# Block summary attention, routed experts and a Mish MLP: side probabilities of two heads turned in one transpose, with the start of the attention put in another order

### Which function is being tuned?

```python
# q, k, v: (2, 8, 768, 64) float32; block, window = 32, 16
k_sum = k.reshape(B, H, nb, block, D).max(axis=3)
v_sum = v.reshape(B, H, nb, block, D).mean(axis=3)
scores_l = scale * np.matmul(q, k.transpose(0, 1, 3, 2))
mask_l = np.abs(pos[:, None] - pos[None, :]) < window
scores_s = scale * np.einsum('bhsd,bhnd->bhsn', q, k_sum) + np.log(block)
scores_all = np.concatenate([np.where(mask_l, scores_l, -1e9), scores_s], axis=-1)
a = np.exp(scores_all - np.max(scores_all, axis=-1, keepdims=True))
a = a / (np.sum(a, axis=-1, keepdims=True) + 1e-09)
x = np.matmul(a, np.concatenate([v, v_sum], axis=2))   # attention
...
e_idx = np.argmax(x @ w_gate + modality_bias[modality_id], axis=1)
out[mask] = gate_w[mask, None] * (np.maximum(x[mask] @ w1[e], 0.0) @ w2[e])
...
h = x @ w_in
g = h * np.tanh(np.where(h > 20.0, h, np.log1p(np.exp(np.minimum(h, 20.0)))))
return g @ w_out
```

### What was edited?

The key columns are kept in the order side, main, side (232 columns). A head of even number takes the last 184 of them (main, then side) and one of odd number the first 184 (side, then main). The exponentials of a pair of heads are written beside each other so that the two sides and 8 zero columns each fill 128 adjacent columns. One transpose turns both sides into the 128 partitions that the side values want, so two 128x128 transposes replace four of 128x64, and one copy by VectorE replaces two. The neighbouring columns of the keys and the block summaries are now written twice: GpSimd copies both sets of neighbours (four copies for each pair of tiles in place of two), ScalarE writes one set of summaries and GpSimd the other. At the start, ScalarE clears the side values of the second batch in place of GpSimd, the first masks are applied ahead of the odd means of the values, and ScalarE takes both halves' exponentials of tile 0 ahead of the copy of its main probabilities. GpSimd's building of the mask (cut below) follows the new columns and copies the side mask once.

```diff
@@ -67,7 +67,12 @@
     KB = 3
     NKT = N // (2 * P)
     assert NKT == B * KB and T == KB + 3
-    NXT, PRV, SUM = P, P + WINDOW, P + 2 * WINDOW
+    WIDE = KEYS + SIDE
+    MAIN, AFTER = SIDE, SIDE + P
+    NXT, PRV, SUM = 0, WINDOW, 2 * WINDOW
+    KEYS_OF = (slice(SIDE, WIDE), slice(0, KEYS))
+    PROBS_OF = (slice(0, KEYS), slice(P + HALF, P + HALF + KEYS))
+    MAIN_OF = (slice(0, P), slice(P + HALF + SIDE, P + HALF + KEYS))
     SCALE = float(D) ** -0.5
     DC = DM // P
     FC = F // P
@@ -120,15 +125,15 @@
             return sb(name, shape, dt, first)
 
         before_f = sa("before_f", [P, P])
-        keysT = sa("keysT", [P, NPAIR, G + 2, KEYS])
+        keysT = sa("keysT", [P, NPAIR, G + 2, WIDE])
         v_tile = sa("v_tile", [P, G, DM])
         v_side = sa("v_side", [P, G, NPAIR, P])
         k_raw = sa("k_raw", [P, KB, H, 2, D])
         q_raw = sa("q_raw", [P, DM])
         qT = sa("qT", [P, NPAIR, P])
-        mask = sa("mask", [P, 3, KEYS])
+        mask = sa("mask", [P, 3, WIDE])
         scores = sa("scores", [P, 2, HG, KEYS])
-        probs = sa("probs", [P, 2, HG * KEYS + HALF - SIDE])
+        probs = sa("probs", [P, 2, HG // 2, P + HALF + KEYS])
         pT_main = sa("pT_main", [P, HG, P])
         pT_side = sa("pT_side", [P, HG // 2, P])
         x_tile = sa("x_tile", [P, DM])
@@ -243,9 +248,14 @@
 
         def keep_keys(copy, odd, two, m, at):
 
-            dst = keysT[odd * D:(odd + 1) * D, :, 2 * m + 1:2 * m + 3, 0:P].rearrange("p c g (n two) -> p c g n two", two=2)
+            dst = keysT[odd * D:(odd + 1) * D, :, 2 * m + 1:2 * m + 3, MAIN:MAIN + P].rearrange("p c g (n two) -> p c g n two", two=2)
             src = bank[two * D:(two + 1) * D, at, :].rearrange("p (c g n) -> p c g n", c=NPAIR, g=2)
             return copy(dst[:, :, :, :, two], src)
+
+        def keep_sums(copy, at, b):
+
+            return copy(keysT[:, :, 1 + b * T:1 + (b + 1) * T, at + SUM:at + SIDE],
+                        sums[:, :, b * NSUM:(b + 1) * NSUM].unsqueeze(2).broadcast_to([P, NPAIR, T, NSUM]))
 
         def keep_means(copy, odd, b, at):
 
...
-            mv = mask[:, :, :]
+            mm = mask[:, :, MAIN:MAIN + P]
+            ms = mask[:, :, 0:SIDE]
             pool.wait_ge(s["masks_made"], 1)
-            g.affine_select(out=mv[:, :, 0:P], in_=mv[:, :, 0:P], compare_op=ALU.is_ge, fill=MASKED / SCALE,
+            g.affine_select(out=mm, in_=mm, compare_op=ALU.is_ge, fill=MASKED / SCALE,
...
+            pool.wait_ge(s["masks_made"], 8)
+            g.tensor_copy(mask[:, :, AFTER:WIDE], ms).then_inc(s["masks_made"], 1)
 
             for e in (0, T):
-                g.memset(keysT[:, :, e + 1, PRV:SUM], 0.0).then_inc(s["edge_zeroed"], 1)
-                g.memset(keysT[:, :, e + T, NXT:PRV], 0.0).then_inc(s["edge_zeroed"], 1)
+                for at in (0, AFTER):
+                    g.memset(keysT[:, :, e + 1, at + PRV:at + SUM], 0.0).then_inc(s["edge_zeroed"], 1)
+                    g.memset(keysT[:, :, e + T, at + NXT:at + PRV], 0.0).then_inc(s["edge_zeroed"], 1)
 
             mw = mean_w[:, :, :].rearrange("p t (a n) -> p t a n", a=2)[:, :, :, 2 * WINDOW:2 * WINDOW + NSUM]
             g.memset(mean_w[:, :, :], 0.0).then_inc(s["means_made"], 1)
@@ -430,15 +444,16 @@
                 hi = 2 * m + 3 if m % KB == KB - 1 else 2 * m + 4
                 pool.wait_ge(s["kT_copied"], 2 * m + 2)
                 pool.wait_ge(s["kT_copied_dve"], 2 * m + 2)
-                g.tensor_copy(keysT[:, :, lo:2 * m + 2, NXT:PRV], keysT[:, :, lo + 1:2 * m + 3, 0:WINDOW]).then_inc(s["sides_copied"], 1)
-                g.tensor_copy(keysT[:, :, 2 * m + 2:hi, PRV:SUM], keysT[:, :, 2 * m + 1:hi - 1, P - WINDOW:P]).then_inc(s["sides_copied"], 1)
+                for at in (0, AFTER):
+                    g.tensor_copy(keysT[:, :, lo:2 * m + 2, at + NXT:at + PRV],
+                                  keysT[:, :, lo + 1:2 * m + 3, MAIN:MAIN + WINDOW]).then_inc(s["sides_copied"], 1)
+                    g.tensor_copy(keysT[:, :, 2 * m + 2:hi, at + PRV:at + SUM],
+                                  keysT[:, :, 2 * m + 1:hi - 1, MAIN + P - WINDOW:MAIN + P]).then_inc(s["sides_copied"], 1)
 
             def spread_sums(b):
 
                 pool.wait_ge(s["sums_made"], (b + 1) * KB)
-                g.tensor_copy(keysT[:, :, 1 + b * T:1 + (b + 1) * T, SUM:KEYS],
-                              sums[:, :, b * NSUM:(b + 1) * NSUM].unsqueeze(2).broadcast_to([P, NPAIR, T, NSUM])
-                              ).then_inc(s["sums_spread"], 1)
+                keep_sums(g.tensor_copy, AFTER, b).then_inc(s["sums_spread"], 1)
 
             g.iota(token_of[:, :, :], pattern=[[P, G], [0, 2]], base=0, channel_multiplier=1).then_inc(s["tokens_numbered"], 1)
             g.iota(row_i[:, :], pattern=[[1, P]], base=0, channel_multiplier=0).then_inc(s["tokens_numbered"], 1)
@@ -449,8 +464,6 @@
             for m in range(KB):
                 sides(m)
             spread_sums(0)
-            g.memset(v_side[:, T:G], 0.0).then_inc(s["side_zeroed1"], 1)
-
             g.memset(before_f[:, :], 1.0).then_inc(s["before_made"], 1)
             g.memset(ones[:, :], 1.0).then_inc(s["before_made"], 1)
             pool.wait_ge(s["before_made"], 2)
@@ -584,21 +597,20 @@
                     for odd in range(2):
                         rows = slice(odd * D, (odd + 1) * D)
                         last = pe.matmul(bank[:, SB + 2 * kk + odd, c * KEYS:(c + 1) * KEYS],
-                                         qT[rows, kk * HG // 2 + c, :], keysT[rows, kk * HG // 2 + c, i + 1, :], start=True, stop=True)
+                                         qT[rows, kk * HG // 2 + c, :], keysT[rows, kk * HG // 2 + c, i + 1, KEYS_OF[odd]], start=True, stop=True)
                 last.then_inc(s["scores_psum"], 1)
 
             def turn_probs(i, kk):
                 pe.wait_ge(s["exp_made"], 2 * i + kk + 1)
                 if i > 0 or kk > 0:
                     pe.wait_ge(s["pT_main_copied"], 2 * i + kk)
-                    pe.wait_ge(s["pT_side_copied"], 4 * i + 2 * kk)
+                    pe.wait_ge(s["pT_side_copied"], 2 * i + kk)
                 for hh in range(HG):
-                    last = pe.transpose(bank[:, PM, hh * P:(hh + 1) * P], probs[:, kk, hh * KEYS:hh * KEYS + P], ident[:, :])
+                    last = pe.transpose(bank[:, PM, hh * P:(hh + 1) * P], probs[:, kk, hh // 2, MAIN_OF[hh % 2]], ident[:, :])
                 last.then_inc(s["pT_main_psum"], 1)
-                for hh in range(HG):
-
-                    at = hh * KEYS + P
-                    last = pe.transpose(bank[0:HALF, PS, hh * P:(hh + 1) * P], probs[:, kk, at:at + HALF], ident[:, :])
+                for c in range(HG // 2):
+
+                    last = pe.transpose(bank[:, PS, c * P:(c + 1) * P], probs[:, kk, c, P:2 * P], ident[:, :])
                 last.then_inc(s["pT_side_psum"], 1)
 
             def weigh_values(i, kk):
@@ -611,7 +623,7 @@
 
                     pe.matmul(bank[:, OB, head * D:(head + 1) * D], pT_main[:, hh, :],
                               v_tile[:, i, head * D:(head + 1) * D], start=(hh == 0), stop=False, skip_group_check=True)
-                pe.wait_ge(s["pT_side_copied"], 4 * i + 2 * kk + 2)
+                pe.wait_ge(s["pT_side_copied"], 2 * i + kk + 1)
                 for hh in range(HG // 2):
                     c = kk * HG // 2 + hh
                     last = pe.matmul(bank[:, OB, c * P:(c + 1) * P], pT_side[:, hh, :], v_side[:, i, c, :],
@@ -635,9 +647,10 @@
             pe.wait_ge(s["means_made"], 4)
             value_means(0, OB)
 
-            pe.wait_ge(s["edge_zeroed"], 4)
-            pe.wait_ge(s["sides_copied"], 2 * KB)
+            pe.wait_ge(s["edge_zeroed"], 8)
+            pe.wait_ge(s["sides_copied"], 4 * KB)
             pe.wait_ge(s["sums_spread"], 1)
+            pe.wait_ge(s["sums_spread_act"], 1)
             score(0, 0)
             score(0, 1)
             pe.wait_ge(s["qT_copied"], 1)
@@ -884,7 +898,7 @@
                     act.wait_ge(s["inv_made"], 2 * (2 * i + kk) - 3)
                     act.wait_ge(s["pT_side_psum"], 2 * i + kk - 1)
                 for hh in range(HG):
-                    last = a.activation(probs[:, kk, hh * KEYS:(hh + 1) * KEYS], scores[:, kk, hh, :], ACT.Exp, scale=-1.0, bias=neg_max[:, kk, hh:hh + 1],
+                    last = a.activation(probs[:, kk, hh // 2, PROBS_OF[hh % 2]], scores[:, kk, hh, :], ACT.Exp, scale=-1.0, bias=neg_max[:, kk, hh:hh + 1],
                                         accum_out=p_sum[:, kk, hh:hh + 1])
                 last.then_inc(s["exp_made"], 1)
 
@@ -896,15 +910,24 @@
                 act.wait_ge(s["xT_psum"], i + 1)
                 a.copy(xT_tile[:, :, :], bank[:, 7, :].rearrange("p (c n) -> p c n", n=P)).then_inc(s["xT_copied"], 1)
 
+            def spread_sums(b):
+                act.wait_ge(s["sums_made"], (b + 1) * KB)
+                keep_sums(a.copy, 0, b).then_inc(s["sums_spread_act"], 1)
+
             keep_q(0)
```

(43 more changed lines are left out.)

### What does the profiler show before the change?

The page is one execution under the profiler, slowest core; times in us unless marked ns, Lnnn a source line. Parts: engine busy times, 40 slices in busy tenths (PEclk is TensorE's granted clock), DMA queues, the critical chain, the costliest instruction groups (busy, mean ns, idle before and its releaser), DMA issues.

```text
span 614.9 us, 9245 instructions
## 1 busy us (share of the span) xinstructions
PE 561.6 (91%) x2965; PEld 462.2 (75%) x2966; DVE 420.4 (68%) x893; ACT 284.3 (46%) x567; POOL 61.3 (10%) x103
## 2 busy tenths in 40 slices
PE   5699999981679999999999999999899999999994
PEld 3388778881467888788888777778688888888883
DVE  6767666648685344623325799999978878888873
ACT  3466567653353224422314566555544444444441
POOL 4200000001440010000121000000110000200002
PEclk9899999995679999999999999999999999999998
DMA  9844312315777001100012233210010000100001
GB/s 196 187 105 98 95 36 70 105 52 197 250 159 285 17 17 34 18 17 17 17 34 69 69 102 104 82 55 2 17 52 1 1 0 0 59 9 0 0 1 68
DMA packets 57628, 41.45 MB, mean 67 GB/s; under 512 B 33408, under 2 KB 47744, under 8 KB 57600
## 3 DMA queue, kind: packets, MB, share of 16 engines
q1 hardware_dynamic: 52912, 34.23, 19.8%
q0 software_dynamic: 2464, 6.83, 3.8%
q10 hardware_dynamic: 2224, 0.04, 0.2%
HBM read 38.32 MB, written 6.30 MB: 73 GB/s over the span
## 4 chain that ended last, share of the span: by engine, by line
PE 66%; DVE 18%; ACT 6%; issue 5%; DMA 2%; DVEq 1%; POOL 1%; POOLq 0%; SPq 0%; ACTq 0%
PE bank L819 14%; PE bank L805 13%; PE bank L785 11%; PE bank L767 9%; PE bank L541 6%; PE bank L612 3%; DVE w_split_all L1362 2%; PE bank L586 2%; ACT act_l L1001 2%; DVE act_r L1349 2%; DVE g_split L1375 2%; DVE e_split L1261 2%; DVE act_e L1343 2%; PE bank L617 2%; ACT act_l L1003 2%
## 5 line engine op out<-in xcount | busy, mean ns | idle before, releaser
L819 PE MATMUL bank<-w_split_all,g_split 128*128 128x512 f32 x564 | 138.6, 395 | 2.3 <-ACT w_raw L1018 1.6
L805 PE MATMUL bank<-yT,w_split_all 128*128 (+1 forms) x576 | 139.0, 390 | 0.8 <-DVE w_split_all L1362 0.8
L819 PEld LDWEIGHTS bank<-w_split_all,g_split 128*128 128x128 f32 x564 | 105.4, 189 | 29.2 <-ACT g_split L1011 5.2
L805 PEld LDWEIGHTS bank<-yT,w_split_all 128*128 128x128 f32 x576 | 108.4, 188 | 24.0 <-issue 1.2
L767 PE MATMUL bank<-e_split,xT_slot 128*128 128x512 f32 x312 | 75.4, 399 | 0.8 <-ACT xT_slot L945 0.8
L785 PE MATMUL bank<-e_split,hT_slot 128*128 128x512 f32 x312 | 74.6, 395 | 0.0
L1307 DVE TENSOR_SCALAR h_slot<-bank 128x512 f32<-128x512 f32 x26 | 17.7, 689 | 80.7 <-PE bank L767 80.7
L767 PEld LDWEIGHTS bank<-e_split,xT_slot 128*128 128x128 f32 x312 | 60.2, 193 | 14.0 <-issue 1.2
L1001 ACT ACTIVATE act_l<-act_e,twos 128x512 f32<-128x512 f32 x48 | 34.8, 725 | 73.6 <-DVE act_e L1343 73.6
L785 PEld LDWEIGHTS bank<-e_split,hT_slot 128*128 128x128 f32 x312 | 58.0, 189 | 11.4
L995 ACT ACTIVATE act_e<-bank 128x512 f32<-128x512 f32 x48 | 28.6, 595 | 48.0 <-PE bank L805 48.0
(11 more groups left out here) (189 smaller groups left out, 738.3 us busy)
## 6 DMA issues: line engine op xcount, KB each, us to landing
e_raw<-in_moe_w_dram SPq DMA_DIRECT2D x32, 512.0 KB
w_raw<-in_moe_w_in_dram SPq DMA_DIRECT2D x16, 256.0 KB, 2.8
w_raw<-in_moe_w_out_dram SPq DMA_DIRECT2D x16, 256.0 KB, 3.0
k_raw<-in_k_dram SPq DMA_DIRECT2D x6, 512.0 KB, 6.3
q_raw<-in_q_dram SPq DMA_DIRECT2D x12, 256.0 KB, 3.1
v_tile<-in_v_dram SPq DMA_DIRECT2D x12, 256.0 KB, 4.8
x_store<-x_tile SPq DMA_DIRECT2D x12, 256.0 KB, 2.1
v_side<-v_tile SPq DMA_DIRECT2D x8, 80.0 KB, 3.0
```

What stands on the lines that cost most here:

```text
L805: last = pe.matmul(bank[:, HIDDEN_BANKS[f % 4], :], w_split(f)[:, wp, 0, c * P:(c + 1) * P], yT[:, yp, c, bass.ds(b * TB, TB)], start=(c = ...
L819: last = pe.matmul(bank[:, OUT0 + t, :], g_split[:, f % 2, gp, t * P:(t + 1) * P], w_split(f)[:, wp, 1, :], start=(f == 0 and gp == 0 and ...
```

### How fast was the old version?

| What | Before |
|---|---|
| Median of 3 runs | 620.78 us (618.56 to 621.94) |
| Profiled execution | 616.7 us, span 614.9 us |
| TensorE matmuls busy in the span | 561.6 us (91%) |
| 20 to 35 us: TensorE, VectorE, ScalarE busy; granted clock | 9.60, 10.36, 8.43 of 15 us; 0.89 |
| 35 to 50 us | 14.11, 10.93, 9.91 of 15 us; 1.00 |
| 95 to 110 us | 15.00, 9.19, 9.79 of 15 us; 1.00 |
| 110 to 125 us | 15.00, 10.10, 9.81 of 15 us; 1.00 |
| 140 to 160 us (routing) | 5.00, 16.56, 6.93 of 20 us; 0.50 |

### Did it help?

The edit saved 1.4% of the run time.

The changed kernel takes 611.20 us (median of 4 runs, 611.12 to 611.91); the kernel before, run beside it, 619.67 us (4 runs, 618.00 to 621.94). The ratio is 0.9859, with a 95% interval of 0.9824 to 0.9895: 8.5 us faster, inside the forecast range. The two profiled executions differ by less: spans of 614.9 and 610.1 us, 4.8 us apart. The gap between 8.5 and 4.8 is the main question of what follows.

The account below looks back on a forecast made before the run. The prediction took TensorE to set the pace of the attention stage of about 140 us. Its terms, 3.7 + 1.8 + 1.7 + 0.5 = 7.7 us saved, led to 613.3 us, range 610.8 to 616.6.

Parts of the forecast that it names:

- the side transposes outside the key tiles: Attention loop: two full transposes replace four, 0.21 us less per half tile, 18 half tiles, 3.7 us.
- the three tiles that also turn keys: Tiles turning the second batch's keys: first half gains 0.38 us of TensorE's wait, second half 0.21; 1.8 us together.
- 1.7 us at the start: Start of attention: masks ahead of the odd means let the exponentials begin about 1.75 us earlier; counted as 1.7 us.
- the last tiles: End of the attention, where the engines wait for each other: perhaps 0.5 us more.
- One copy of 128x256: VectorE, key tiles: should cost as much as one of two side copies, of 0.42 us, gaining the 0.38 us wait.
- The clearing of side values: Start: moved to ScalarE, it falls into idle time, and so brings and costs nothing.
- the 1.76 us of the reordering: Start: VectorE's time for the odd means, which stood ahead of the first masks and now follows them.
- The copy of main probabilities: ScalarE, tile 0: although behind the second exponentials, it would still end some 1.7 us earlier than before.
- The rival of the forecast: Start delays first value products, ScalarE's exponentials bound the loop: about 621.5 us; chances within 0.5% 0.06, slower 0.02.

### Why was the prediction near in size and wrong in three of its terms?

The forecast was 613.3 us, with 7.7 us gained in four terms: 3.7 us from the side transposes outside the key tiles, 1.8 us in the three tiles that also turn keys, 1.7 us at the start, and 0.5 us in the last tiles. (From the 620.78 us of before, 7.7 us less is 613.1; the 0.2 us bear on nothing.) The kernel took 611.2 us, 8.5 us less. That the totals agree is in part luck: the attention loop was counted too high, and the start gained more in the medians than its term, for reasons that the forecast did not have.

**The main cause that the traces show is the halved side transposes: 4.3 us, in every one of them.** From the scaling of tile 0's output to that of tile 11's, the six traces of kernels with four side transposes a half tile show 99.89 to 99.92 us, and the five of kernels with two show 95.56 to 95.58 us, whatever the start looks like. With the transposes alone the kernel took 613.88 us against 618.98 (ratio 0.9919, 0.9890 to 0.9948). From 95 to 125 us TensorE is busy without a gap, so its work is the time: a plain tile fell from 8.18 to 7.75 us, 0.43 us for two halves, against the 0.42 us (2 x 0.21) of the forecast. That step was right.

**The key tiles and the last tiles were counted too high.** The forecast had 0.59 us for each key tile: in its first half the full wait of 0.38 us for the second side copy, and 0.21 us in its second half. Measured, the steps from one output to the next fell by 0.20 us (9.76 to 9.56), 0.45 and 0.44 us, 1.09 us in all in place of 1.8. The first halves did well. One copy of 128x256 took 0.39 us, as forecast, and the wait fell from 0.38 to 0.16 us on top of the shorter transposes, some 0.44 us together where the wait stood. (It stood in tiles 2, 3 and 4, each of which follows a tile whose keys VectorE still has to sum, and not in tile 1. Tile 4 turns no keys, and its step fell by 0.67 us.) The second halves gave nothing. There TensorE next waits for ScalarE, first for the copy of the transposed x and then for that of the keys, so it only reaches those waits earlier. Tile 2 before and after:

```profile
49.57 0.59 ACT L897 COPY xT_tile<-bank 128x512 f32<-128x512 f32 x1 [1.51 <-PE bank L541]
...
52.21 0.66 PE L541 MATMUL bank<-ident,q_raw 128*128 128x128 f32 x4 [0.52 <-ACT keysT L248]
```

```profile
48.91 0.59 ACT L911 COPY xT_tile<-bank 128x512 f32<-128x512 f32 x1 [1.07 <-PE bank L554]
...
49.55 0.42 PEld L560 LDWEIGHTS bank<-ident,k_raw 128*128 128x128 f32 x4 [0.26 <-ACT xT_tile L911]
...
51.55 0.66 PE L554 MATMUL bank<-ident,q_raw 128*128 128x128 f32 x4 [0.52 <-ACT keysT L253]
```

From the side products (48.39 us before, 47.73 after) to the transposes of q it is 3.82 us in both. The step to the last output fell by 0.01 us (6.39 to 6.38) in place of about 0.5, for a like reason: what the first half saves is waited for at ScalarE's copy of the main probabilities, 0.24 us before and 0.46 after, and what the second half saves at its copy of the transposed x (from the main transposes to the gate's products it is 0.93 us in both). The first of these waits, before and after:

```profile
130.23 1.10 PE L612 MATMUL bank<-v_tile,pT_main 128*128 128x64 f32 x8 [0.24 <-ACT pT_main L893]
```

```profile
125.91 1.10 PE L624 MATMUL bank<-v_tile,pT_main 128*128 128x64 f32 x8 [0.46 <-ACT pT_main L907]
```

The loop gave 4.3 us where 3.7 + 1.8 + 0.5 = 6.0 had been forecast (some 0.4 of it for tile 0, ahead of the first output).

**The start was forecast as a fixed 1.7 us, from VectorE's order alone; neither the cause nor the size holds.** Three things were missed:

- The clearing of side values was said to fall into idle time and to bring nothing. But while GpSimd's memset of 2.66 us ran, a VectorE step on 12 columns took 3.53 us; with ScalarE clearing it took 0.93 us, and with the clearing given back to GpSimd, and nothing else changed, 3.53 us again. This freed 2.6 us ahead of the first masks, more than the 1.76 us of the reordering. Not all of it was used, as the masks then waited 1.09 us for the scores: given back to GpSimd, the clearing delayed the first transposes by 1.13 us (25.36 against 24.23). The Trainium skill, page "SBUF — State Buffer", section "Who interferes with whom", has a rule for this: VectorE and GpSimd share a port pair, a `tensor_scalar` is among the operations that can take it, and whoever comes second is blocked for the whole instruction. By that rule, the trace agrees: the step came second to GpSimd's copy (from 16.03 us), which the memset followed at once, and it ended at 19.61 us, when the memset (16.63 to 19.29 us) was over.
- The copy of main probabilities was said to end some 1.7 us earlier, and it did (27.20 against 28.82 us). But it now stands behind the second exponentials and can hold up the value products. With the clock held high in both, the new start brought tile 0's output forward by 1.31 us (34.28 to 32.97), though its transposes began 2.58 us earlier (27.19 to 24.61): TensorE waited 1.23 us for that copy.
- TensorE's clock was left out altogether. After the gap ahead of tile 0 it fell to 0.50 in every kernel whose gap was not filled: from 27 to 30 us in the first trace of before, from 24 to 34 us after the change. So the first transposes came 2.88 us earlier and the output of tile 0 at the same time, 35.64 against 35.65 us. Putting 18 transposes whose result is not used into the gap kept the clock at 1.00 and brought that output to 32.47 us. The Trainium skill, page "TensorE: Matmul & The Clock Gate", section "What's actually happening", says that the gate is set by how busy TensorE has been recently; the fillings of both gaps agree.

GpSimd and VectorE at the first of these points, in the kernel before:

```profile
16.03 0.67 POOL L439 COPY keysT<-sums 128x576 f32<-128x576 f32 x1 [0.84 <-DVE sums L1066]
16.08 3.53 DVE L1132 TENSOR_SCALAR id_f<-id_f 128x12 f32<-128x12 f32 x1
...
16.63 2.66 POOL L452 MEMSET v_side<- 128x3072 f32 x1
```

**Where the other half of the 8.5 us lies stays open.** The trace of before that the forecast rested on was a good execution of it. In a second one the clock was low at the start until 36.6 us, and tile 0's output came at 38.96 us. Measured against that, the changed kernel (35.64 and 35.51 us) is 3.3 to 3.5 us ahead at tile 0, and 7.6 to 7.8 us at the end of the attention; against the first, 0 and 4.3. In the mean of two traces each, the spans differ by 9.0 us: 1.7 us at tile 0, 4.3 in the loop, and 2.9 behind the attention, where the change touches nothing. Two traces each are too few for a mean.

The clock is a likely carrier of part of it. With half clock being one of two levels, 2 x (1 - mean clock) x span is the time spent low, and over 19 runs of before on one chip the span grew by 0.50 us for each microsecond of it (correlation 0.89; 0.49 and 0.84 over 13 runs on another, 0.34 and 0.75 over 17 on a third). This does not tell cause from effect, since a late transfer that leaves TensorE idle can lengthen the span and lower its mean clock as well. The new start alone, with four side transposes, spent 37.9 us low in the mean against 46.9 us on its chip, and took 612.97 us against 618.98; again 40.2 against 49.2 us, and 615.37 us against 620.91. At 0.34 to 0.50 us for each, these 9 us make 3.1 to 4.5 of the 5.5 to 6.0 us, as an estimate. Filling the gap of the kernel before, with nothing else changed, gave 3.6 us (616.69 against 620.30).

Four findings stand against putting the whole remainder on the clock at tile 0. The changed kernel's mean low time is only 2.8 us below that of before on the one chip where both are known (46.4 against 49.2 us), about 1 to 1.4 us by the same estimate. The parts alone gave 5.1 and 6.0 us and together 8.5. The new start with its gap filled and the clock at 1.00 gained 3.5 us (616.82 against 620.30), less than unfilled, and filling the gap of the changed kernel gained nothing in the median. And in its two traces the new start alone brings tile 0's output only to 34.84 and 34.96 us, against 35.65 and 38.96.

Other losses lie behind the attention. In the second execution of before the experts waited for weights and took 162.7 us in place of 157.5; in the first, the MLP ran at a clock of 0.76 from 441 to 448 us, and two groups of its products took 7.58 us together where they took 5.96 after the change. Late expert weights made that stretch 159.7 to 162.7 us in three of the six traces with four side transposes, against 157.0 to 158.3 in the other eight; one of the five with two waited for them too, for 0.8 us. These are too few to call it an effect of the change.

The rival of the forecast, that the second exponentials and the odd means would hold up the first value products and make the loop bound by ScalarE, did not come true in the changed kernel: at half clock its scores ran until 27.27 us, and the products began at 27.34. With the gap filled its first half shows, as a wait of 1.2 to 1.45 us, once. Its second half shows nowhere: from 95 to 125 us TensorE has no gap, and ScalarE is busy 10.8 of 15 us.

### What carries over to other kernels?

Where TensorE has no gap, count its instructions: with half as many side transposes, twice as full, a half tile lost 0.22 us, and where a copy by ScalarE came next it lost nothing. A stretch between two fixed points of the timeline, here untouched by start and end, shows this to 0.03 us when the totals scatter by 7 us. After a gap, look at the granted clock where the saved time is to be spent: here a start 2.88 us earlier left nothing at the first output. Take a second profile before believing the first, as two executions of one kernel differed by 3.31 us at that same output. And an idle engine is not free to use while a neighbour can be held by what it does, as VectorE was here for 2.6 us.

### What did the runs show that had not been expected?

- The same kernel, unchanged, spent 3 us at half clock at its start in one execution and 10 us in another, with the first transposes at 27.11 and 27.45 us and TensorE busy from there on. With the 0.34 us of the later start, this moved tile 0's output by 3.31 us.
- Eighteen transposes of the identity (2.13 us) in a gap of 2.5 us kept the clock at 1.00 for the whole attention loop; so did 44 (4.97 us) in the gap of before. The 3.2 us that the 18 gave at tile 11 did not reach the median.
- Inside the loop one transpose costs TensorE the same pitch of 0.11 us whether it loads 64 columns of probabilities or 128 (four occupy the weight path for 0.44 and 0.47 us), so the half-filled ones were nearly as dear as full ones.
